# Gate logits computed in quarters on four 32-column tiles, and added by a second product

## The chip, the cores and the metric

One core of one Trainium2 chip. The metric is the device time of one execution in microseconds (us). The kernel before took 442.7 us in the median of 3 runs (439.44 to 444.29).

## The reference, cut to what matters

Retention attention over 4 batches, 8 heads, 576 positions and 64 columns a head gives x with 2304 tokens and 512 columns. A gate then picks one of 8 experts for each token, and a two-layer expert network with capacity 576 is applied.

```
scores = q @ k.T / sqrt(64);  ret = scores * gamma_h ** (i - j) for j <= i
x = (ret @ v), heads side by side                       # [2304, 512]
logits = x @ w_gate                                     # [2304, 8]
e = argmax(logits);  gate_w = softmax(logits)[e]
slot = how many earlier tokens chose e                  # kept if slot < 576
out = gate_w * relu(x @ w1[e]) @ w2[e]                  # kept tokens, else 0
```

The change is in the line `logits = x @ w_gate` only.

## The kernel before, in words

There are two stages. The first makes x, the logits and the table of slots; the second is the loop over the eight experts. The change touches only the first.

The first stage works on chunks of C = 96 tokens, NC = 6 to a batch, 24 in all. `n` is the number of a chunk, `b` its batch, `c` its place in the batch. The order on each engine is written out by hand, one program per engine with semaphores between them: `body(0)` is written out, batches 1 and 2 are a loop, `body(3)` is written out again (`by_batch`). Engines execute their own queue strictly in order.

TensorE, per chunk (function `batch`, line 528): `inter` (L441, the state times the scaled q, not for c = 0), `intra` (L451, v times the masked scores; waits for the mask), then `add_state` (L459, for c < 5) or, for c = 5, `make_map` of the batch before (L503); then `scores` of the next chunk (L427); at c = 1 `count_before` of the batch before (L487 to L492); then `turn_chunk` (L470, four transposes of x) and `gate_logits` (L477). `gate_logits` has turned x, 128 x 96, stationary and the gate weights, 128 x 8, moving, and adds four products, one for each 128 columns of x, in one PSUM tile of 96 x 8. `keep_warm` (L520) are products whose result is not used.

`inter`, `intra` and `add_state` write 64 columns of stationary operand to partitions 0 to 63 or 64 to 127 in turn; `scores` reads 64 partitions in turn. The turn and the gate products use the array whole.

VectorE, per chunk (line 884): `mask(n)` (L785, two operations on the scores of chunk n), `copy_logits(n-1)` (L789), and then, for the batch before: at c = 0 `pick_expert` (L810 to L820), at c = 1 `positions` (L847 to L851), which waits for `count_before`, at c = 2 `gate_parts` (L826 to L838), at c = 3, 4, 5 two `slots` each (L867), which `make_map` needs, and at c = 5 `take_map` (L858, L860). In batch 0 at c = 2 and 3 it does two `w_low` instead (L776).

ScalarE, per chunk (line 664): `copy_xT` (L656), the state copies (L675), at c = 2 and 3 of batch 0 two `w_high` (L651), `copy_x` (L662), and at c = 1 the exponential (L683). GpSimd scales q and k (L346, L351) and in the last batch clears three buffers (L358). SP issues all loads (L279, L280, L285, L295 to L304) and the stores of x (L313).

After the last chunk the logits of the last chunk are copied, and `pick_expert`, `positions`, `slots`, `gate_parts`, `make_map` and the gathers follow one another before the expert loop starts.

Of the kernel before, what the change touches and what calls it, by code (L numbers as in the profile page):

```python
# [19 lines left out]
BATCH, HEADS, SEQ, DH = 4, 8, 576, 64  # L20
# [36 lines left out]
K_IOTA = K_TP + NC * 3  # L57
K_ALL = K_IOTA + CAP


def shape_constants():

    gamma = 1.0 - 2.0 ** (-5.0 - np.arange(HEADS))
    pos = np.arange(SEQ).reshape(NC, C).T
    k = np.zeros((C, K_ALL), np.float64)
    row, col = np.arange(C)[:, None], np.arange(C)[None, :]
    head = 2 * np.arange(PAIRS)[None, :] + np.arange(2)[:, None]
    back = np.maximum(col - row, 0)
    k[:, K_MASK:K_DK] = np.where(
        (col >= row)[:, None, None, :], gamma[head][None, :, :, None] ** back[:, None, None, :], 0.0  # L70
    ).reshape(C, -1) / np.sqrt(DH)
    k[:, K_IOTA:K_ALL] = np.arange(CAP)
    k[:, K_DK:K_RANK] = (gamma ** -pos[:, :, None].astype(np.float64)).reshape(C, -1)
    k[:, K_RANK:K_UPPER] = np.tile(E - np.arange(E), NC)
    k[:, K_UPPER:K_ONES] = col > row
    k[:, K_ONES:K_TP] = 1
    tp = np.ones((C, NC, 3))
    tp[:, :, 0] = np.arange(NC)
    tp[:, :, 1] = np.arange(C)[:, None]
    k[:, K_TP:K_IOTA] = tp.reshape(C, -1)  # L80
    qd = gamma[head][:, None, :, None] ** np.arange(SEQ) / np.sqrt(DH)
    qd = np.broadcast_to(qd, (2, DH, PAIRS, SEQ)).reshape(128, PAIRS, SEQ)
    return k.astype(np.float32), np.ascontiguousarray(qd.astype(np.float32)), np.eye(128, dtype=np.float32)

# [26 lines left out]

def retention_moe(nc, qk, kv, w_gate, w1, w2, consts, qdecay, eye, out):
    f32, f32r, bf16, i32 = mybir.dt.float32, mybir.dt.float32r, mybir.dt.bfloat16, mybir.dt.int32
# [4 lines left out]
    with ExitStack() as ctx:  # L118
# [25 lines left out]
        with ExitStack() as one:  # L144
            def s1(name, shape, dt=f32):
                return sb(name, shape, dt, one)

            const = s1("const", [C, K_ALL])
            wg = s1("wg", [128, DC, E])
            qk_raw = s1("qk_raw", [128, 3, 2, PAIRS, C])  # L150
# [42 lines left out]
        state_ps = bank[6][:, 0:PAIRS * DH].rearrange("p (a n) -> p a n", a=PAIRS)  # L193
        logit_ps = bank[1][0:C, 0:E]

        M0 = WA
# [31 lines left out]
        x_turned = sem("x_turned")  # L228
        xT_copied = sem("xT_copied")
        logits_made = sem("logits_made")  # L230
        logits_copied = sem("logits_copied")
# [45 lines left out]
        def _(sp):  # L277
# [21 lines left out]
            sp.dma_start(ident[:, :], eye).then_inc(ident_in, 16)  # L299
            sp.dma_start(wg[:, :, :], w_gate.rearrange("(a p) e -> p a e", p=128)).then_inc(gate_in, 16)  # L300
            sp.dma_start(q_dec[:, :, :], qdecay).then_inc(q_dec_in, 16)
# [27 lines left out]
        @block.gpsimd  # L329
        def _(pool):  # L330
            pool.memset(zeros[:, :], 0.0).then_inc(zero_made, 1)
            pool.memset(state[:, :, :], 0.0).then_inc(zero_made, 1)
# [87 lines left out]
        def _(pe):  # L420
# [43 lines left out]
            def turn_chunk(n):  # L464
# [6 lines left out]
                last.then_inc(x_turned, 1)  # L471

            def gate_logits(n):

                wait(pe, logits_copied, n)
                for d in range(DC):
                    last = pe.matmul(logit_ps, xT[:, d, :], wg[:, d, :], start=(d == 0), stop=(d == DC - 1))  # L477
                last.then_inc(logits_made, 1)

# [48 lines left out]
            def batch(b, first, last):  # L528
                for c in range(NC):
                    n = b * NC + c  # L530
                    inter(b, c)
                    intra(b, c)
                    if c < NC - 1:
                        add_state(b, c)
                    elif not first:
                        make_map(b - 1)
                    if not (last and c == NC - 1):
                        scores(b + (c + 1) // NC, (c + 1) % NC)
                    if not first and c == 1:

                        count_before(b - 1)
                    if first and c == 0:
                        pe.wait_ge(ident_in, 16)
                        pe.wait_ge(gate_in, 16)
                    turn_chunk(n)
                    gate_logits(n)
            by_batch(pe, batch)
            keep_warm(2)
            count_before(BATCH - 1)
# [93 lines left out]
        def _(act):  # L643
# [10 lines left out]
            def copy_xT(n):  # L654
                act.wait_ge(x_made, n + 1)
                act.activation(xT[:, :, :], xT_ps, ACT.Copy).then_inc(xT_copied, 1)  # L656

            def copy_x(b, c):
                act.wait_ge(x_turned, b * NC + c + 1)

                wait(act, x_stored[c % 2], 16 * (b * NC // 2 + c // 2))
                act.activation(x_nat[:, c % 2, :], x_ps[0:C, :], ACT.Copy).then_inc(x_copied, 1)  # L662

            def batch(b, first, last):
                for c in range(NC):
# [11 lines left out]
                    if first and 1 < c < 4:  # L677
                        w_high(0, 2 * c - 4)
                        w_high(0, 2 * c - 3)
                    copy_x(b, c)  # L680
                    if not first and c == 1:
                        act.wait_ge(dif_made, b)
                        act.activation(l_exp[:, :, :], l_dif[:, :, :], ACT.Exp).then_inc(exp_made, 1)  # L683
# [368 lines left out]
```

## Time and profile before

| | us |
|---|---|
| median of 3 runs | 442.7 |
| the profiled execution | 443.09 |
| its span, first to last instruction | 441.1 |
| TensorE products busy | 385.3 |
| VectorE busy | 219.4 |
| ScalarE busy | 185.4 |
| GpSimd busy | 133.3 |
| mean granted TensorE clock | 0.927 |

A line of the profile names the source line, the engine, the operation, what it writes and reads, and a count; the times are start and length in us, or busy time in total and the mean length in ns of one. PE is TensorE, DVE VectorE, ACT ScalarE, POOL GpSimd, SPq the queue of SP. A float32 product appears as two passes, so four products are x8. Products overlap, so that the difference of two starts says more than a length. The idle time before an instruction stands in brackets, with what ended it.

### The profile page before, as it was taken

What the parts mean: (1) busy time and instruction counts of PE and PEld (TensorE: products, weight loads), DVE (VectorE), ACT (ScalarE), POOL (GpSimd) and SP (SyncE); (2) the same over time, 40 slices, a digit from 0 to 9 for tenths busy, and PEclk for the clock granted to TensorE, in tenths of its full rate; (3) what the DMA queues carried; (4) which work ended last, traced back from release to release, by engine and by line L of the source; (5) the groups of instructions that cost most, each with busy time, mean ns of one, the idle gap of its engine ahead of it and who ended that gap; (6) DMA issues with size and microseconds to landing.
All of it is one profiled execution on the core that took longest, in us unless ns stands there. A gap on an engine that the chain in (4) does not pass through costs nothing.

```text
span 441.1 us, 10744 instructions
## 1 busy us (share of the span) xinstructions
PE 385.3 (87%) x3553; PEld 354.4 (80%) x3554; DVE 219.4 (50%) x445; ACT 185.4 (42%) x367; POOL 133.3 (30%) x131
## 2 busy tenths in 40 slices
PE   7889999989988799769788997997998799899990
PEld 3879899879953699759778995996998799898980
DVE  2144665772772476246416552752754465654730
ACT  1243434323410365245325453643654455554730
POOL 1532344465203610620160036017006204204012
PEclk9997999986996999889988999999799599999997
DMA  8887988766898345424433443544444344452001
GB/s 270 236 272 236 328 241 248 210 201 194 280 312 257 107 158 162 137 96 145 169 111 115 143 143 116 190 146 131 165 144 142 125 163 143 135 172 78 7 0 47
DMA packets 26858, 73.60 MB, mean 167 GB/s; under 512 B 7050, under 2 KB 7178, under 8 KB 26704
## 3 DMA queue, kind: packets, MB, share of 16 engines
q1 hardware_dynamic: 20432, 63.77, 44.8%
q0 software_dynamic: 6400, 9.46, 7.0%
q8 instruction: 18, 0.29, 0.3%
q14 instruction: 8, 0.07, 0.0%
HBM read 64.81 MB, written 19.92 MB: 192 GB/s over the span
## 4 chain that ended last, share of the span: by engine, by line
PE 74%; issue 7%; DVE 6%; DMA 5%; another core or an unknown queue 3%; ACT 2%; SPq 1%; POOL 1%; POOLq 0%; ACTq 0%; DVEq 0%
PE bank L571 17%; PE bank L573 16%; PE bank L572 15%; PE bank L427 4%; PE bank L451 4%; PE bank L559 3%; PE bank L441 3%; PE bank L477 3%; PE bank L470 3%; PE bank L564 2%; PE bank L459 2%; DMA q_dec<-in_qdecay 2%; DMA qk_raw<-in_qk 2%; DVE at_slot L867 1%
## 5 line engine op out<-in xcount | busy, mean ns | idle before, releaser
L571 PE MATMUL bank<-m_hi,w_hi 128*128 x512 | 160.4, 313 | 15.3 <-ACT y_nat L694 8.2
L573 PE MATMUL bank<-m_lo,w_hi 128*128 x512 | 156.8, 306 | 5.8 <-issue 5.7
L572 PE MATMUL bank<-m_hi,w_lo 128*128 x512 | 157.5, 308 | 1.9 <-issue 1.9
L571 PEld LDWEIGHTS bank<-m_hi,w_hi 128*128 128x128 f32 x512 | 100.0, 195 | 23.9 <-issue 22.1
L776 DVE TENSOR_TENSOR w_lo<-w_raw,w_hi 128x512 fp32r<-128x512 f32 x128 | 89.9, 704 | 38.5 <-ACT w_hi L651 38.3
L572 PEld LDWEIGHTS bank<-m_hi,w_lo 128*128 128x128 f32 x512 | 100.4, 196 | 3.6 <-issue 3.4
L573 PEld LDWEIGHTS bank<-m_lo,w_hi 128*128 128x128 f32 x512 | 99.9, 195 | 3.7 <-issue 3.7
L368 POOL DMA_INDIRECT out<-y_nat,slot_row x40 | 42.6, 1066 | 197.7 <-ACTq L757 179.1
L651 ACT ACTIVATE w_hi<-w_raw 128x512 fp32r<-128x512 f32 x128 | 80.2, 628 | 25.0 <-PE bank L573 24.9
L953 DVE SCALAR_TENSOR_TENSOR m_lo<-bank,m_hi 128x384 fp32r<-128x384 f32 x64 | 35.5, 555 | 74.5 <-ACT m_hi L733 51.4
L733 ACT ACTIVATE m_hi<-bank 128x384 fp32r<-128x384 f32 x64 | 31.5, 492 | 75.5 <-PE bank L573 38.8
L362 POOL DMA_INDIRECT x_gat<-x_rows,slot_row x37 | 37.4, 1011 | 14.8 <-issue 9.8
L785 DVE TENSOR_TENSOR probs<-bank,const 96x384 f32<-96x384 f32 x48 | 24.4, 548 | 33.9 <-PE bank L427 33.5
L346 POOL TENSOR_TENSOR qs<-qk_raw,q_dec 128x384 f32<-128x384 f32 x20 | 20.8, 1042 | 42.0 <-DMA qk_raw<-in_qk 34.4
L656 ACT ACTIVATE xT<-bank 128x384 f32<-128x384 f32 x24 | 11.8, 491 | 51.0 <-PE bank L451 51.0
L351 POOL TENSOR_TENSOR k_sc<-kv_raw,const 96x512 f32<-96x512 f32 x20 | 21.2, 1060 | 27.7 <-DMA kv_raw<-in_kv 18.4
L451 PE MATMUL bank<-probs,kv_raw 96*64 96x96 f32 x384 | 23.7, 273 | 4.8 <-DVE probs L785 4.7
L949 DVE TENSOR_TENSOR m_lo<-bank,m_hi 128x512 f32 (+1 forms) x24 | 15.6, 686 | 24.5 <-ACT m_hi L690 18.2
L690 ACT ACTIVATE m_hi<-bank 128x512 f32 (+1 forms) x24 | 13.4, 598 | 33.8 <-issue 19.1
L713 ACT ACTIVATE y_sb<-bank 128x384 f32<-128x384 f32 x32 | 15.8, 492 | 25.1 <-PE bank L573 25.1
L427 PE MATMUL bank<-qk_raw 64*96 64x96 f32 x384 | 24.8, 275 | 0.6 <-DMA qk_raw<-in_qk 0.6
L451 PEld LDWEIGHTS bank<-probs,kv_raw 96*64 96x64 f32 x384 | 20.2, 155 | 6.0 <-issue 4.3
(87 smaller groups left out, 370.0 us busy)
## 6 DMA issues: line engine op xcount, KB each, us to landing
w_raw<-in_moe_w SPq DMA_DIRECT2D x64, 512.0 KB, 3.3
qk_raw<-in_qk SPq DMA_DIRECT2D x24, 384.0 KB, 3.8
kv_raw<-in_kv SPq DMA_DIRECT2D x24, 384.0 KB, 4.9
x_rows<-x_nat SPq DMA_DIRECT2D x24, 192.0 KB, 4.5
out<-zeros SPq DMA_DIRECT2D x12, 384.0 KB, 4.7
q_dec<-in_qdecay SPq DMA_DIRECT2D x1, 1152.0 KB, 8.0
out<-y_nat,slot_row POOLq DMA_INDIRECT x40
x_gat<-x_rows,slot_row POOLq DMA_INDIRECT x37
```

Source lines behind the costliest of these rows:

```text
L362: pool.indirect_dma_start(out=dst[:, g, :], out_offset=None, in_=x_rows[:, :], in_offset=bass.IndirectOffsetOnAxis(ap=slot_row[:, g, e:e + ...
L368: pool.indirect_dma_start(out=out[:, :], out_offset=bass.IndirectOffsetOnAxis(ap=slot_row[:, g, e:e + 1], axis=0), in_=y_nat[:, g, :], in_ ...
L427: last = pe.matmul(score_ps[0:C, u, p * C:(p + 1) * C], qk_raw[r, c % 3, 1, p, :], qk_raw[r, c % 3, 0, p, :], start=True, stop=True, skip_ ...
L451: last = pe.matmul(xT_ps[r, p, :], kv_raw[:, c % 3, 1, 2 * p + u, :], probs[:, u, p, :], start=(c == 0 and p == 0), stop=(p == PAIRS - 1), ...
L571: pe.matmul(dst, w_hi[:, s, i, :], hi[:, i, cols], start=(i == 0), stop=False)
L572: pe.matmul(dst, w_lo[:, s, i, :], hi[:, i, cols], start=False, stop=False)
L573: last = pe.matmul(dst, w_hi[:, s, i, :], lo[:, i, cols], start=False, stop=(i == K4 - 1))
L651: act.activation(w_hi[:, j % SLOTS], w_raw[j // 2][:, j % 2 * 512:j % 2 * 512 + 512].rearrange("p (k n) -> p k n", k=K4), ACT.Copy).then_i ...
L733: last = act.activation(m_hi[:, H0 + j, 0:WA], ring[j % SLOTS][:, 0:WA], ACT.Relu)
L776: dve.tensor_tensor(w_lo[:, j % SLOTS], w_raw[j // 2][:, j % 2 * 512:j % 2 * 512 + 512].rearrange("p (k n) -> p k n", k=K4), w_hi[:, j % S ...
L785: dve.tensor_tensor(probs[:, u], src, decay[:, u], ALU.mult).then_inc(masked, 1)
L953: return dve.scalar_tensor_tensor(out=m_lo[:, H0 + f, cols], in0=src, scalar=0.0, in1=m_hi[:, H0 + f, cols].bitcast(f32), op0=ALU.max, op1 ...
```

## The change

The gate weights become the stationary operand: `wg` is now [128, 4, 32], zero but for its first 8 columns. Each of the four 128-column parts of x has a product of its own, with turned x moving, that writes 32 partitions of bank 5: 4 x 32 x 96. ScalarE copies these to `lT`. A second product, with `lT` stationary and the 0/1 matrix `pick` (128 x 8) moving, adds the four quarters and turns them back: 96 x 8 in the same PSUM tile as before. It is issued one chunk later, after `intra` of the next chunk, and for the very last chunk after the loop. `copy_logits` on VectorE is not moved in its queue. `wg` is cleared by GpSimd before its load, for which SP waits, and `pick` is one more load.

```
+            sp.wait_ge(zero_made, 1)
+            sp.dma_start(wg[:, :, 0:E], w_gate.rearrange("(a p) e -> p a e", p=128)).then_inc(gate_in, 16)
+            sp.dma_start(quarters[:, :], pick).then_inc(gate_in, 16)
             sp.dma_start(q_dec[:, :, :], qdecay).then_inc(q_dec_in, 16)
...
+            pool.memset(wg[:, :, :], 0.0)
             pool.memset(zeros[:, :], 0.0).then_inc(zero_made, 1)
...
+            def gate_quarters(n):
+                wait(pe, lT_copied, n)
+                for d in range(DC):
+                    last = pe.matmul(lT_ps[d * Q:(d + 1) * Q, :], wg[:, d, :], xT[:, d, :], start=True, stop=True,
+                                     skip_group_check=True)
+                last.then_inc(lT_made, 1)
+
             def gate_logits(n):
+                pe.wait_ge(lT_copied, n + 1)
                 wait(pe, logits_copied, n)
-                for d in range(DC):
-                    last = pe.matmul(logit_ps, xT[:, d, :], wg[:, d, :], start=(d == 0), stop=(d == DC - 1))
-                last.then_inc(logits_made, 1)
+                pe.matmul(logit_ps, lT[:, :], quarters[:, :], start=True, stop=True).then_inc(logits_made, 1)
...
                     intra(b, c)
+                    if not (first and c == 0):
+                        gate_logits(n - 1)
...
                         pe.wait_ge(ident_in, 16)
-                        pe.wait_ge(gate_in, 16)
+                        pe.wait_ge(gate_in, 32)
                     turn_chunk(n)
-                    gate_logits(n)
+                    gate_quarters(n)
             by_batch(pe, batch)
+            gate_logits(BATCH * NC - 1)
...
+            def copy_quarters(n):
+                act.wait_ge(lT_made, n + 1)
+                wait(act, logits_made, n)
+                act.activation(lT[:, :], lT_ps, ACT.Copy).then_inc(lT_copied, 1)
...
                     copy_x(b, c)
+                    copy_quarters(n)
```

## Rows read from the trace of the kernel before

**Rows 1.** The page, part 1: busy us, share of the span and instructions.
```profile
PE 385.3 (87%) x3553; PEld 354.4 (80%) x3554; DVE 219.4 (50%) x445; ACT 185.4 (42%) x367; POOL 133.3 (30%) x131
```

**Rows 2.** Order of time, batch 1, c = 4 to batch 2, c = 0.
```profile
62.95 0.92 PE L427 MATMUL bank<-qk_raw 64*96 64x96 f32 x16
63.81 0.64 PE L470 MATMUL bank<-ident,xT 128*96 128x128 f32 x4
64.28 0.77 PE L477 MATMUL bank<-wg,xT 128*96 128x8 f32 x8
64.98 0.88 PE L441 MATMUL bank<-qs,state 128*64 128x96 f32 x16
65.09 0.16 DVE L789 COPY logits<-bank 96x8 f32<-96x8 f32 x1
65.17 0.94 DVE L867 TENSOR_SCALAR at_slot<-const,pos 96x576 bf16<-96x576 f32 x2
65.69 0.83 PE L451 MATMUL bank<-probs,kv_raw 96*64 96x96 f32 x16
66.36 1.14 PE L503 MATMUL bank<-at_slot,payload 96*48 96x384 bf16 x12
67.42 0.92 PE L427 MATMUL bank<-qk_raw 64*96 64x96 f32 x16
68.49 1.02 DVE L785 TENSOR_TENSOR probs<-bank,const 96x384 f32<-96x384 f32 x2
...
71.43 0.20 DVE L820 TENSOR_TENSOR onehot<-ranked,r_max 96x48 bf16<-96x48 f32 x1
```

**Rows 3.** Order of time, batch 2, c = 2 and 3.
```profile
77.37 0.23 ACT L683 ACTIVATE l_exp<-l_dif 96x48 f32<-96x48 f32 x1
...
78.30 0.15 DVE L789 COPY logits<-bank 96x8 f32<-96x8 f32 x1
...
78.44 0.88 PE L451 MATMUL bank<-probs,kv_raw 96*64 96x96 f32 x16 [0.18 <-DVE probs L785]
...
83.26 0.88 PE L451 MATMUL bank<-probs,kv_raw 96*64 96x96 f32 x16 [0.64 <-DVE probs L785]
```

**Rows 4.** Order of time, batch 3, `intra` of c = 2 and of c = 3.
```profile
110.65 0.88 PE L451 MATMUL bank<-probs,kv_raw 96*64 96x96 f32 x16 [0.33 <-DVE probs L785]
...
114.66 0.83 PE L451 MATMUL bank<-probs,kv_raw 96*64 96x96 f32 x16
```

**Rows 5.** Order of time, batch 1, scores for c = 3.
```profile
55.03 0.92 PE L427 MATMUL bank<-qk_raw 64*96 64x96 f32 x16 [0.62 <-DMA qk_raw<-in_qk]
```

**Rows 6.** Order of time, batch 2, c = 5.
```profile
90.72 3.89 DVE L867 TENSOR_SCALAR at_slot<-const,pos 96x576 bf16<-96x576 f32 x2
...
94.67 0.34 PE L503 MATMUL bank<-at_slot,payload 96*48 96x384 bf16 x2 [1.79 <-DVE at_slot L867]
```

**Rows 7.** Order of time, the last chunk.
```profile
124.32 0.64 PE L470 MATMUL bank<-ident,xT 128*96 128x128 f32 x4
...
125.00 0.59 ACT L662 ACTIVATE x_nat<-bank 96x512 f32<-96x512 f32 x1 [1.04 <-PE bank L470]
...
125.61 0.16 DVE L789 COPY logits<-bank 96x8 f32<-96x8 f32 x1 [0.25 <-PE bank L477]
```

**Rows 8.** Order of time, the start.
```profile
3.06 0.43 SPq L300 DMA_DIRECT2D wg<-in_moe_w_gate  x1
...
11.69 1.04 POOL L351 TENSOR_TENSOR k_sc<-kv_raw,const 96x512 f32<-96x512 f32 x1 [9.13 <-DMA q_dec<-in_qdecay]
```

**Rows 9.** Order of time, batch 0, c = 2 and 3.
```profile
26.16 1.15 ACT L651 ACTIVATE w_hi<-w_raw 128x512 fp32r<-128x512 f32 x2
...
30.25 0.88 PE L451 MATMUL bank<-probs,kv_raw 96*64 96x96 f32 x16 [2.09 <-DVE probs L785]
```

**Rows 10.** Stretches of time: engines' busy us, PEclk the granted clock, DMA share, GB/s.
```profile
97.00:107.00 10.00, 10.00 (x112) 9.51 (x114) 2.39 (x10) 2.41 (x7) 5.62 (x4) 0.51 0.69 213
```

More of the change, by code:

```diff
@@ L58 @@
 K_ALL = K_IOTA + CAP
+Q = 32
 def shape_constants():
@@ L82, in shape_constants @@
     qd = np.broadcast_to(qd, (2, DH, PAIRS, SEQ)).reshape(128, PAIRS, SEQ)
-    return k.astype(np.float32), np.ascontiguousarray(qd.astype(np.float32)), np.eye(128, dtype=np.float32)
+    pick = np.zeros((DC, Q, E), np.float32)
+    pick[:, :E] = np.eye(E)
+    pick = pick.reshape(128, E)
+    return k.astype(np.float32), pick, np.ascontiguousarray(qd.astype(np.float32)), np.eye(128, dtype=np.float32)
 def wait(eng, sem, value):
@@ L109, in by_count, with retention_moe @@
         by_count(eng, count, body, sizes[half:])
-def retention_moe(nc, qk, kv, w_gate, w1, w2, consts, qdecay, eye, out):
+def retention_moe(nc, qk, kv, w_gate, w1, w2, consts, pick, qdecay, eye, out):
     f32, f32r, bf16, i32 = mybir.dt.float32, mybir.dt.float32r, mybir.dt.bfloat16, mybir.dt.int32
@@ L148, in retention_moe @@
             const = s1("const", [C, K_ALL])
-            wg = s1("wg", [128, DC, E])
+            wg = s1("wg", [128, DC, Q])
+            lT = s1("lT", [128, C])
+            quarters = s1("quarters", [128, E])
             qk_raw = s1("qk_raw", [128, 3, 2, PAIRS, C])
@@ L194, in retention_moe @@
         logit_ps = bank[1][0:C, 0:E]
+        lT_ps = bank[5][:, 0:C]
         M0 = WA
@@ L229, in retention_moe @@
         xT_copied = sem("xT_copied")
+        lT_made = sem("lT_made")
+        lT_copied = sem("lT_copied")
         logits_made = sem("logits_made")
@@ L299, in _ @@
             sp.dma_start(ident[:, :], eye).then_inc(ident_in, 16)
-            sp.dma_start(wg[:, :, :], w_gate.rearrange("(a p) e -> p a e", p=128)).then_inc(gate_in, 16)
+            sp.wait_ge(zero_made, 1)
+            sp.dma_start(wg[:, :, 0:E], w_gate.rearrange("(a p) e -> p a e", p=128)).then_inc(gate_in, 16)
+            sp.dma_start(quarters[:, :], pick).then_inc(gate_in, 16)
             sp.dma_start(q_dec[:, :, :], qdecay).then_inc(q_dec_in, 16)
@@ L1039 @@
     nc = _bacc.Bacc("TRN2", target_bir_lowering=False, num_devices=1)
-    consts, qdecay, eye = shape_constants()
+    consts, pick, qdecay, eye = shape_constants()
     qk = np.stack([turned_heads(inputs["q"]), turned_heads(inputs["k"])], 3)
@@ L1043 @@
     laid = {**inputs, "qk": qk, "kv": kv, "moe_w1": by_columns(inputs["moe_w1"]), "moe_w2": by_columns(inputs["moe_w2"])}
-    given = [(n, np.ascontiguousarray(laid[n])) for n in _INS] + [("consts", consts), ("qdecay", qdecay), ("eye", eye)]
+    given = [(n, np.ascontiguousarray(laid[n])) for n in _INS] + [("consts", consts), ("pick", pick), ("qdecay", qdecay), ("eye", eye)]
     arrays, args = {}, []
```

## The prediction

> **What bounds the kernel now.** I read the page first: TensorE is busy for 87% of the span [rows 1]. The change touches only the first stage, before the expert loop, so I then read the order of work there, chunk by chunk. A chunk in mid-batch is a closed cycle on TensorE: scores start at 62.95, turn at 63.81, gate products at 64.28, `inter` at 64.98, `intra` at 65.69 [rows 2]. Between products it does not idle, so what is taken from that cycle is gained, as long as nothing else is late. From here on I is the start of `intra` of a chunk, and all prices are start to start.
>
> What else is nearly late is VectorE. `mask(n)` takes 1.02 us and may start only when the scores are done; `intra(n)` waits for it. In the same queue sit `copy_logits`, `slots`, `gate_parts` and `positions`. In three places of a batch the mask, not TensorE, decides: at c = 2, behind `positions`, which waits for `count_before` (`intra` at 78.44, idle 0.18); at c = 3, behind `gate_parts` (`intra` at 83.26, idle 0.64) [rows 3]; and at c = 0, behind `make_map` and `take_map` (mask at 68.49) [rows 2]. VectorE has 50% busy time, but that average says nothing at these three places.
>
> **The change, TensorE's part.** Removed: four products with turned x stationary, 8 passes (a float32 product is two), 64.28 to 64.98 = 0.70 us [rows 2]. Added instead: 8 passes with 96 columns moving, on four 32-column tiles. The trace has no 32-column tile. Nearest is `intra`, 16 passes of 96 columns on two 64-column tiles in 0.67 us (65.69 to 66.36), 0.042 a pass; `inter`, the same 16 passes but right after whole-array products, takes 0.71 [rows 2]. So a change of tiling costs something, at least 0.04. If four tiles overlap twice as well as two, the passes are 8 x 0.021 = 0.17; if no better than two, 0.34. With two changes of tiling around them (0.04 to 0.2 in all, see below) the bounds are 0.21 and 0.53. I take 0.30, near the low end, because the pairs in the trace overlap fully. TensorE saves 0.40.
>
> Then `gate_logits(n-1)`, 2 whole-array passes, goes between `intra` and the state products, both tiled. Low bound: 2/8 of 0.70 = 0.18. High bound: the scores, 16 passes of 96 columns between work of other tilings, take 0.86 (62.95 to 63.81) against the 0.67 of `intra` [rows 2]; the 0.19 more is my price of going into another tiling and out, and doubled it gives 0.55. I take 0.18 + 0.22 = 0.40. So TensorE's own cycle comes out even: 0.40 saved, 0.40 added. The Trainium skill (TensorEngine Tiling, Key Properties) says that changing the tiling mode drains TensorE, which speaks against this change; its table there allows up to 4x for four column tiles. By the 4x alone, with no drain, the two parts would cost the two low ends and the cycle would be some 0.3 us shorter; with the drain it is even, which is how I read the rows.
>
> **VectorE's part, the dearer one.** Before, the products of chunk n-1 were done before `intra(n)` began, and `copy_logits(n-1)` followed the mask at once: 78.30 with `intra` at 78.44 [rows 3], 65.09 with `intra` at 65.69 [rows 2]. Now `gate_logits(n-1)` stands behind `intra(n)`, which waits for mask(n). So VectorE must stand still from its mask until `intra` and the new product are through: I + 0.67 + 0.40 + 0.11 = I + 1.18 (the 0.11 is what the copy at 65.09 trails the `inter` at 64.98 by [rows 2]). All that is queued behind that copy moves with it:
>
> - c = 3 and 4: two `slots` of 0.94 together [rows 2] end at I + 2.2, and the next mask can't start before the scores end at about I + 2.6. Nothing lost.
> - c = 0: `pick_expert` ended at 71.63, which is 2.06 after `intra` [rows 2] (the mask ended at 69.51, so I = 69.57). Moved by 1.19 it ends at I + 3.25; the next mask must start by I + 2.9 to be no brake. I take **+0.3** once: batch 1 is waiting for loads soon after, and in batch 3 TensorE is at its slow clock and has cover.
> - c = 1 to c = 2: the chain goes `intra`, product, state, scores, `count_before`, `positions`, mask. The 0.40 of the product is on it, the saved 0.40 comes after it and becomes idle time. 3 batches x 0.4 = **+1.2**.
> - c = 2 to c = 3: the copy moves from I - 0.14 to I + 1.18, and `gate_parts` and the mask with it. Batch 2 was already bound there: +1.3. Batch 3 (`intra` 110.65 to 114.66, about a normal cycle [rows 4]) has 0.1 of cover: +1.2. Batch 1 waits there for a load (idle 0.62 until 55.03 [rows 5]): 0. Together **+2.5**.
> - c = 5: both `slots` are needed by `make_map`. Before they were done at 65.17 + 0.94 = 66.11, ahead of the map products at 66.36; now at I + 2.2 = 67.9. The last map product then starts at I + 2.3 and the scores at I + 2.5, against 67.42 = I + 1.73 [rows 2]: +0.8, and `take_map` and the next mask are behind it, so the saved 0.40 is no help. In batch 3 the last turn is as late. 3 x 0.8 = **+2.4**. In batch 2 the pair of `slots` took 3.89 instead of 0.94, and TensorE stood 1.79 us [rows 6]. By the row, the pair only shifts, +0.8. The Trainium skill (SBUF, SBUF: two separate sides) says that VectorE and GpSimd lock a shared pair of ports for a whole instruction; by that rule the moved pair would meet GpSimd's clearing and scaling from their start and the term would be nearer 1.2. I keep 0.8.
> - The end: before, the last logits were copied 1.29 us after the turn started (124.32 to 125.61). Now ScalarE first copies x (125.00, 0.59 long [rows 7]), then the quarters: a copy of 96x48 takes 0.23 [rows 3], that of 96x512 0.59, so for 96 columns about 0.27; then the product and its latency, about 0.4. That is 1.95: **+0.65**.
>
> ScalarE's new copy is elsewhere hidden: it follows `copy_x` and ends some 1.3 us after the turn starts, while the next `copy_xT` comes at about 2.7 and the new product, which waits for it, at about 2.6. If that cover were gone each chunk would pay up to 0.27.
>
> **Start and first batch.** SP issues one more transfer ahead of q_dec, at 0.43 as for `wg`, and GpSimd's first scaling at 11.69 waits for q_dec [rows 8]. If the landing is set by bytes ahead of it the delay is 0, if by the issue 0.43; GpSimd's clearing of `wg` ahead of `zeros` is a small part of a microsecond and SP's new wait for it comes long after. I take **+0.4**. The transfer of `pick` (4 KB) and the wider stride of `wg` weigh nothing. At c = 2 and 3 of the first batch ScalarE splits weights after the state copies (26.16), VectorE follows, and TensorE stands 2.09 until 30.25 [rows 9]. The product delays the state by 0.4; the second time the slower clock gives some cover: **+0.7**. Of all this the 0.62 at 55.03 [rows 5] absorbs **-0.6**.
>
> Sum: 0.4 + 0.7 - 0.6 + 0.3 + 1.2 + 2.5 + 2.4 + 0.65 = 7.55. The profiled execution took 443.09 us (span 441.1), 0.4 over the median of the runs, 442.7. 443.1 + 7.5 = **450.6**. From the expert loop on nothing is changed; it only starts later.
>
> **Rivals.**
> 1. *TensorE's prices are at their low ends* (0.21 and 0.18). Some 10 chunks that no mask bounds gain 0.3 each (-3.1), the c = 1 term falls to 0.5 and the c = 2 term by 0.4: about 446.5, within 1%. For it: pairs of tiles overlap fully. Against: `inter` and the scores are dearer than `intra` for as many passes.
> 2. *VectorE's waits are covered*, because its shifted operations meet fewer of GpSimd's (such a meeting cost 3 us [rows 6]), and TensorE's saving of up to 0.3 x 24 reaches the end: 436 to 438, faster. This is the other side. It decides if the masks of c = 2 and 3 are done in time, for which `gate_parts` would have to shrink by over 1.3 us.
> 3. *Four tiles overlap no better than two*: 0.53 for the quarters, +0.23 in each of some 12 chunks, 2.8 more: 453.4.
> 4. *The clock falls once more.* After the stall to 94.67 [rows 6] the granted clock was 0.51 over 97 to 107 us [rows 10], the 1.2 GHz level of the two. The idle 0.64 before 83.26 becomes about 1.9. One more such stretch of 10 us costs nearly half of it, 4.7: over 455.
>
> **How the numbers follow.** Chances: forecast (448 to 452.5) 0.44, rival 1 0.22, rival 2 0.06, rival 3 0.13, rival 4 0.15. About 1%, 4.4 us, can be told from no change. Slower than 447.1: forecast, 3 and 4, less a little of the forecast's low tail: 0.69. Faster than 438.3: 0.06. Between: 0.25. The range leaves out rival 2 and the far end of rival 4: 445 to 456.5.
>
> **What would show it.** In the changed trace: `copy_logits` starts over 1 us after the start of `intra` in every chunk, with VectorE idle before it; `intra` to state products grows from 0.67 to 1.07; turn to `inter` shrinks from 1.17 to about 0.8; idle before `intra` at c = 2 and c = 3 grows to about 0.6 and 1.9; `make_map` stands for its last `slots` in all three batches. I am wrong if `copy_logits` doesn't move, if the new product takes under 0.2, or if the first gather after the stage starts less than 3 us later.

## The result, and the profile after

The changed kernel took 453.12 us in the median of 4 runs (451.34 to 454.79), the kernel before 441.47 (439.44 to 444.29) beside it: a ratio of 1.026, interval 1.018 to 1.034. Forecast were 450.6, slower, and a range of 445 to 456.5. Some executions of a kernel are over 1.5% longer than its fastest; medians and ranges here and below hold them, ratios leave them out. The profiled execution took 454.5, its span 452.7 against 441.1, at a mean granted clock of 0.926 against 0.927. Line numbers from here on are those of the changed kernel: `scores` L439, `inter` L453, `intra` L463, state L471, turn L482, quarters L489, the new 0/1 product L498, `make_map` L523, mask L815, `copy_logits` L819, `slots` L897. Where a run has other numbers, it says so.

The page, part 1 and the group of `intra` in part 5 (busy, mean ns, then idle before and its cause):

```profile
PE 385.4 (85%) x3601; PEld 341.8 (76%) x3602; DVE 217.7 (48%) x445; ACT 188.9 (42%) x391; POOL 134.1 (30%) x132
L463 PE MATMUL bank<-probs,kv_raw 96*64 96x96 f32 x384 | 21.7, 257 | 12.1 <-DVE probs L815 12.1
```

TensorE has the same busy time as before [rows 1], so the 11.6 us are idle time or fall between products, and the second row says where most of the idle time is: `intra` stands 12.1 us for the mask. Before it was 4.8.

Order of time, batch 1 c = 5 to batch 2 c = 0 (start, length, engine, line, in brackets the idle time before), the answer to [rows 2]:

```profile
68.23 0.64 PE L482 MATMUL bank<-ident,xT 128*96 128x128 f32 x4
68.81 0.37 PE L489 MATMUL bank<-xT,wg 128*32 128x96 f32 x8
69.11 0.88 PE L453 MATMUL bank<-qs,state 128*64 128x96 f32 x16
69.82 0.83 PE L463 MATMUL bank<-probs,kv_raw 96*64 96x96 f32 x16
70.58 0.34 PE L498 MATMUL bank<-quarters,lT 128*96 128x8 f32 x2
70.85 1.52 PE L523 MATMUL bank<-at_slot,payload 96*48 96x384 bf16 x12
70.95 0.16 DVE L819 COPY logits<-bank 96x8 f32<-96x8 f32 x1 [1.59 <-PE bank L498]
...
74.45 0.88 PE L463 MATMUL bank<-probs,kv_raw 96*64 96x96 f32 x16 [0.35 <-DVE probs L815]
```

The copy starts 1.13 us after `intra`, where before it started 0.60 ahead of it, and VectorE stood 1.59 for it. On TensorE the quarters take 0.30 (68.81 to 69.11) where the four products took 0.70. The turn before them takes 0.58 instead of 0.47. From `intra` to whatever follows there are 1.03 us instead of 0.67.

Order of time, batch 2, c = 2 to 4, the answer to [rows 3]:

```profile
83.94 0.88 PE L463 MATMUL bank<-probs,kv_raw 96*64 96x96 f32 x16 [0.58 <-DVE probs L815]
...
85.13 0.16 DVE L819 COPY logits<-bank 96x8 f32<-96x8 f32 x1 [1.24 <-PE bank L498]
...
89.06 1.01 DVE L815 TENSOR_TENSOR probs<-bank,const 96x384 f32<-96x384 f32 x2
90.12 0.88 PE L463 MATMUL bank<-probs,kv_raw 96*64 96x96 f32 x16 [1.88 <-DVE probs L815]
...
91.81 1.56 PE L439 MATMUL bank<-qk_raw 64*96 64x96 f32 x16
...
95.74 0.83 PE L463 MATMUL bank<-probs,kv_raw 96*64 96x96 f32 x16
```

This is the heart of it. The copy is late, `gate_parts` behind it is late, the mask of c = 3 starts at 89.06, and TensorE idles 1.88 where it idled 0.64. Then comes something that the mask does not explain: c = 3 to c = 4 takes 5.62 us instead of 4.02, with no idle time, and the scores take 1.56 for 0.92. The windows (per engine busy time and count, then granted clock, DMA share, GB/s) show the clock at its 1.2 GHz level from 1 to 2 us after the end of each of the two stalls at c = 3 (at 60.13 and 90.12):

```profile
61.00:64.60 3.60, 3.60 (x40) 3.12 (x38) 1.71 (x5) 1.25 (x3) 0.99 (x1) 0.53 0.27 89
91.90:95.30 3.40, 3.40 (x34) 2.57 (x36) 1.44 (x3) 1.52 (x4) 1.20 (x1) 0.50 0.01 2
```

Batch 1, c = 3, had idle time before the scores for a load [rows 5], and none before `intra`. Now `intra` waits for the mask too. Order of time with GpSimd's scaling (POOL) between VectorE's small operations of `gate_parts` (L856 to L868):

```profile
55.25 0.16 DVE L819 COPY logits<-bank 96x8 f32<-96x8 f32 x1 [1.24 <-PE bank L498]
...
55.73 1.04 POOL L363 TENSOR_TENSOR k_sc<-kv_raw,const 96x512 f32<-96x512 f32 x1
55.99 0.82 DVE L861 CAST kinds<-gate 96x6 bf16<-96x6 f32 x1
...
57.88 1.27 DVE L868 TENSOR_TENSOR payload<-kinds,onehot 96x288 bf16<-96x288 bf16 x1
...
59.07 1.01 DVE L815 TENSOR_TENSOR probs<-bank,const 96x384 f32<-96x384 f32 x2
...
60.13 0.88 PE L463 MATMUL bank<-probs,kv_raw 96*64 96x96 f32 x16 [1.77 <-DVE probs L815]
```

The cast of 96x6 elements takes 0.82 where it overlaps a scaling, and the payload product 1.27; in the same place before they took 0.18 and 0.46. From the copy to the mask there are 3.82 us here.

Batch 2, c = 5, the answer to [rows 6], and the last chunk and first gather, to [rows 7]:

```profile
101.03 3.19 DVE L897 TENSOR_SCALAR at_slot<-const,pos 96x576 bf16<-96x576 f32 x2
...
103.12 0.34 PE L523 MATMUL bank<-at_slot,payload 96*48 96x384 bf16 x2 [1.45 <-DVE at_slot L897]
...
135.00 0.64 PE L482 MATMUL bank<-ident,xT 128*96 128x128 f32 x4
...
136.46 0.33 PE L498 MATMUL bank<-quarters,lT 128*96 128x8 f32 x2 [0.52 <-ACT lT L685]
...
136.83 0.16 DVE L819 COPY logits<-bank 96x8 f32<-96x8 f32 x1 [0.80 <-PE bank L498]
...
148.79 1.21 POOL L374 DMA_INDIRECT y_nat<-x_rows,slot_row  x1 [20.44 <-issue]
```

The map products stand 1.45 for their `slots`. At the end the 0/1 product waits for ScalarE's copy of the quarters, and the last logits are copied 1.83 after the turn instead of 1.29. The first gather of the second stage started at 137.89 before, and starts at 148.79 now, so the stage that the change touches holds 10.9 of the 11.6 us.

### The profile page after: what moved, and what is told of

Same layout as the page of the kernel before. It is cut to its first block, busy times and chain, and to the rows that moved or that the text cites. A ratio compares the mean times of both kernels' runs of the same rounds, so it can differ in the third digit from the quotient of the medians.

```text
span 452.7 us, 10912 instructions
## 1 busy us (share of the span) xinstructions
PE 385.4 (85%) x3601; PEld 341.8 (76%) x3602; DVE 217.7 (48%) x445; ACT 188.9 (42%) x391; POOL 134.1 (30%) x132
## 4 chain that ended last, share of the span: by engine, by line
PE 73%; DVE 9%; issue 7%; another core or an unknown queue 3%; DMA 3%; ACT 2%; SPq 1%; POOL 1%; POOLq 0%; ACTq 0%; DVEq 0%
PE bank L594 17%; PE bank L596 16%; PE bank L595 15%; PE bank L463 4%; PE bank L439 4%; PE bank L471 3%; PE bank L582 3%; PE bank L453 2%; PE bank L482 2%; PE bank L587 2%; DVE probs L815 2%; DMA q_dec<-in_qdecay 2%; DVE at_slot L897 2%; PE bank L498 1%
## 5 line engine op out<-in xcount | busy, mean ns | idle before, releaser
L815 DVE TENSOR_TENSOR probs<-bank,const 96x384 f32<-96x384 f32 x48 | 24.4, 547 | 23.0 <-PE bank L439 22.5
L463 PE MATMUL bank<-probs,kv_raw 96*64 96x96 f32 x384 | 21.7, 257 | 12.1 <-DVE probs L815 12.1
L363 POOL TENSOR_TENSOR k_sc<-kv_raw,const 96x512 f32<-96x512 f32 x20 | 21.3, 1064 | 31.5 <-DMA kv_raw<-in_kv 21.1
L463 PEld LDWEIGHTS bank<-probs,kv_raw 96*64 96x64 f32 x384 | 18.2, 143 | 14.4 <-issue 7.8
L691 ACT ACTIVATE x_nat<-bank 96x512 f32<-96x512 f32 x24 | 14.2, 592 | 30.3 <-PE bank L482 30.2
```

The lines of the kernel that those rows point to most:

```text
L363: pool.tensor_tensor(k_sc[:, c % 2], kv_raw[:, c % 3, 0], decay, ALU.mult).then_inc(k_scaled, 1)
L463: last = pe.matmul(xT_ps[r, p, :], kv_raw[:, c % 3, 1, 2 * p + u, :], probs[:, u, p, :], start=(c == 0 and p == 0), stop=(p == PAIRS - 1), ...
L815: dve.tensor_tensor(probs[:, u], src, decay[:, u], ALU.mult).then_inc(masked, 1)
```

## The experiments

My theory: the loss is VectorE's. Its copy stands for a product that comes after `intra`, and everything queued behind is late. Rival A: the whole-array product between tiled ones is what costs. Rival B: the clock, which falls after the stalls, holds most of it. A "step" below is the time between the starts of `intra` of two chunks, as its difference from the kernel before (batches 1, 2, 3 in turn). Beside e1 to e4 the kernel before took 439.59 (435.54 to 453.48, 13 runs).

**e1: the copy moved behind VectorE's other work of the chunk** (`pick_expert`, `gate_parts`, `slots`), but for c = 0, where `pick_expert` needs it.

```
-                    if not (first and c == 0):
-                        copy_logits(n - 1, (c - 1) % NC)
                     if not first and c == 0:
+                        copy_logits(n - 1, (c - 1) % NC)
...
+                    if c > 0:
+                        copy_logits(n - 1, (c - 1) % NC)
```

> The change whole, but on VectorE the copy of the logits of chunk n-1 stands behind the other work of chunk n (behind positions, gate_parts, slots), except at c = 0, where pick_expert needs it. TensorE's and ScalarE's order is that of the change. Theory A (VectorE's queue waits for the product and carries the delay into the mask): the steps to c = 3 (1.4 each) and from c = 5 to c = 0 (0.75 to 1.0 each) fall back to about 0.1, and the slow-clock stretches behind the stall at c = 3 go: 443 to 446. Rival B (the cost is TensorE's own: two changes of tiling around the product): at most 1 us better than the change, above 451.

Measured: 441.92 (441.39 to 442.99), ratio 1.013, interval 1.006 to 1.020. Order of time, batch 2, c = 2 and 3:

```profile
78.65 0.88 PE L463 MATMUL bank<-probs,kv_raw 96*64 96x96 f32 x16 [0.50 <-DVE probs L815]
79.46 0.34 PE L498 MATMUL bank<-quarters,lT 128*96 128x8 f32 x2
...
81.94 0.15 DVE L819 COPY logits<-bank 96x8 f32<-96x8 f32 x1
...
83.08 0.88 PE L463 MATMUL bank<-probs,kv_raw 96*64 96x96 f32 x16
```

The product is where it was, only the copy gave way, and `intra` of c = 3 has no idle time before it: step c = 2 to 3 is +0.14, -0.40, +0.11 against +1.37, +1.36, +1.43 in the change, c = 3 to 4 +0.16, +0.11, +0.11 against +1.64, +1.60, +0.16. So by the ratios (1.013 against 1.026) the order in VectorE's queue holds about half of the loss, clock included; the intervals just meet, so the half is rough. The rest stays without it: c = 1 to 2 (+0.47, +0.43), `make_map` (+0.38, +0.47), +0.11 in a quiet chunk, the start and the end. The two profiles alone would mislead here: e1's has its first gather at 136.46, ahead of the 137.89 before, since the slow stretch of batch 3 [rows 10] is missing in it (c = 0 to 1 and c = 1 to 2: -2.44 and -0.76).

**e2: the kernel before, with VectorE's wait alone.** TensorE's program is that of the kernel before.

```
-            def copy_logits(n, c):
+            def copy_logits(n, c, behind=True):
+                if behind:
+                    dve.wait_ge(x_made, n + 2)
                 dve.wait_ge(logits_made, n + 1)
```

> The kernel before, products untouched, with one wait added: VectorE's copy of the logits of chunk n-1 also waits until intra of chunk n is done, as it must in the change. Theory A: TensorE gets no new work, yet the masks at c = 3 and at c = 0 are late by about 1.0 and 0.5 a batch, and the clock may fall behind the first: 446 to 450. Rival B (TensorE's tiling changes are the cost): 441 to 442, no change.

Measured: 453.22 (448.69 to 458.25), ratio 1.035, interval 1.019 to 1.051. That is more than I had expected, and no less than the whole change. Order of time, batch 2, c = 2 and 3 (`intra` is L451, the mask L785, the copy L791):

```profile
86.94 0.88 PE L451 MATMUL bank<-probs,kv_raw 96*64 96x96 f32 x16 [0.18 <-DVE probs L785]
87.86 0.16 DVE L791 COPY logits<-bank 96x8 f32<-96x8 f32 x1 [0.98 <-PE bank L451]
...
91.71 1.01 DVE L785 TENSOR_TENSOR probs<-bank,const 96x384 f32<-96x384 f32 x2
92.77 1.52 PE L451 MATMUL bank<-probs,kv_raw 96*64 96x96 f32 x16 [1.65 <-DVE probs L785]
```

The wait alone makes the same late mask (steps c = 2 to 3: +1.29, +1.01, +1.96) and a loss after it as in the change (c = 3 to 4: +2.47, +1.56, +1.62); quiet chunks at the full clock are unchanged. Rival A falls as the main cause: here is no new product. The ratio is not VectorE's share of the change, though. The profiled execution is the longest of the four (458.25), and much of it is the clock: the granted clock is 0.55 over 61 to 72.5 us, behind the stall of batch 1, and 0.50 over 106.5 to 120, behind that of `make_map` in batch 2. The mean granted clock of the other three is low too, 0.912 to 0.919, against 0.930 to 0.949 in the shorter runs of the kernel before beside it.

**e3: the 0/1 product beside the turn, one chunk later still.** The product of chunk n-1 stands between turn and quarters of chunk n, next to other whole-array work; the copy on VectorE is that of chunk n-2, long done when it is reached; `pick_expert` moves to c = 1.

```
                     intra(b, c)
-                    if not (first and c == 0):
-                        gate_logits(n - 1)
...
                     turn_chunk(n)
+                    if not (first and c == 0):
+                        gate_logits(n - 1)
                     gate_quarters(n)
...
-                    if not (first and c == 0):
-                        copy_logits(n - 1, (c - 1) % NC)
+                    if not (first and c < 2):
+                        copy_logits(n - 2, (c - 2) % NC)
```

> The change, with the 0/1 product of chunk n-1 issued right after the turn of chunk n, next to whole-array work, and its copy on VectorE behind the mask of chunk n+1; pick_expert moves to c = 1. Theory A: no stall of VectorE, and the product costs TensorE about 0.2 instead of 0.36: 1 to 3 us under the run with the later copy, 441 to 444. Rival B alone: the tiling changes go too, so it would also be fast, but the run with the later copy would not.

Measured: 434.35 (430.56 to 436.78, 10 runs), ratio 0.991, interval 0.985 to 0.997: better than expected, and a little faster than before. A quiet chunk is 0.21 shorter. With `pick_expert` at c = 1 the step c = 1 to 2 is dearer, +1.38 and +1.39, and in batch 2 a stall of 1.59 at c = 3 and a slow stretch behind it cost +0.75 and +1.31. In this profile the largest gain is in batch 2, c = 5: the step to c = 0 is 2.03 shorter, and the two after it, which before lay at the 1.2 GHz level [rows 10], 3.54 and 1.21. Another 4.3 us come from the first batch, where the kernel before had a mean granted clock of 0.52 over 31.5 to 38.5 us and e3 one of 1.00; that the edit did this isn't shown.

Order of time, batch 2, c = 5 of e3:

```profile
89.14 0.94 DVE L897 TENSOR_SCALAR at_slot<-const,pos 96x576 bf16<-96x576 f32 x2
...
89.91 1.06 POOL L363 TENSOR_TENSOR k_sc<-kv_raw,const 96x512 f32<-96x512 f32 x1 [6.14 <-DMA kv_raw<-in_kv]
```

The pair of `slots` takes 0.94 instead of 3.89 [rows 6], since it starts 0.77 ahead of GpSimd's scaling and ends as that has hardly begun; before it started 0.20 ahead of it (90.72 and 90.92). The start of the pair relative to GpSimd's work decides that, as rival 2 of the prediction had it. In the profiles of e3, e8 and e9 the pair starts 0.70 to 0.86 ahead of that scaling and takes 0.94; in the other eleven it starts at most 0.41 ahead, or behind, and takes 3.19 to 4.70.

**e4: the stall at c = 3 filled with 7 unused products.** They go to free columns of bank 4 between `inter` and `intra` in batches 1 to 3, while x is being accumulated in the others. The output of this kernel is another, so x, and with it the load of the experts, can't be taken as the same: only the first stage is read.

```
+                    if not first and c == 3:
+                        for _ in range(7):
+                            pe.matmul(bank[4][0:C, 384:512], zeros[:, 0:C], zeros[:, 0:128], start=True, stop=True,
+                                      skip_group_check=True)
```

> The change, with seven unused products (1.5 us) put between inter and intra at c = 3 of batches 1 to 3, where TensorE idles about 1.9 us. They fill idle time only. If the steps of 1.6 from c = 3 to c = 4 in batches 1 and 2 are the slow clock that follows the idle time, they go and the time is 449 to 451; if they have another cause, nothing changes: 453.

Measured: 446.16 (441.58 to 450.9), a time that is not to be compared. Steps c = 3 to 4: +0.16, +0.11, +0.16 instead of +1.64, +1.60, +0.16.

**e5: the same with bank 1**, which holds the logits and is free once they are copied; all outputs are computed.

```
+                    if not first and c == 3:
+                        pe.wait_ge(logits_copied, n - 1)
+                        for _ in range(2):
+                            pe.matmul(bank[1][0:C, 128:512], zeros[:, 0:C], zeros[:, 0:384], start=True, stop=True,
+                                      skip_group_check=True)
```

> The change, with two unused products of 384 columns (about 1.3 us) between inter and intra at c = 3 of batches 1 to 3, written to free columns of bank 1, so that the result is that of the change. Theory (the 1.6 us more from c = 3 to c = 4 are the slow clock that follows 1.9 us of idle TensorE): those steps fall to about 0.1, the time lies 2 to 4 us under the change's: 449 to 451, or a ratio of about 1.02 to the kernel before. If the clock isn't the cause: 1.026 again.

Measured: 451.29 (450.19 to 452.07), ratio 1.018, interval 1.009 to 1.026; the kernel before 443.62 beside it. Order of time, batch 2, c = 3 and 4 (the unused products are L555, the mask is L820):

```profile
86.97 1.53 PE L555 MATMUL bank<-zeros 96*96 96x384 f32 x4
88.95 0.88 PE L463 MATMUL bank<-probs,kv_raw 96*64 96x96 f32 x16 [0.45 <-DVE probs L820]
...
90.64 0.92 PE L439 MATMUL bank<-qk_raw 64*96 64x96 f32 x16
```

The mask is as late (step c = 2 to 3: +0.98, +1.38, +1.67), but TensorE does not stand for all of it, the scores take 0.92 again, and c = 3 to 4 is +0.16, +0.11, +0.16. So the slow step after the stall is the clock's, and comes from the idle time. It is worth about 3 us of the profiled 11.6 (1.48 + 1.49, the differences of the two steps). The median doesn't separate it: the intervals of 1.018 and 1.026 overlap. Rival B has a share, not most. Nor does each such stall bring the clock down: from batch 1 on TensorE stood for 1.5 to 2.8 us 17 times in the 14 profiles, and 14 times the granted clock was at its lower level within 3 us of the end of the idle time, 3 times it stayed at 1.00. In e4 and e5, with the stall filled at six places, it fell at none of them.

**e6 and e10: the kernel before with one whole-array product more behind `intra`**, 8 columns of zeros (e6 one run, e10 four). **e7 and e11: the same on a 64-column tile.** They measure the disputed price by itself.

```
                     intra(b, c)
+                    pe.matmul(bank[5][0:C, 0:E], zeros[:, 0:C], zeros[:, 0:E], start=True, stop=True,
+                              skip_group_check=True)
```

```
                     intra(b, c)
+                    pe.matmul(bank[5][0:64, 0:E], zeros[:, 0:64], zeros[:, 0:E], start=True, stop=True,
+                              skip_group_check=True)
```

> The kernel before with one unused whole-array product (96 stationary columns, 8 moving, two passes) behind intra in each chunk; nothing waits for it. Theory: what follows intra starts 0.36 later as in the change, 0.19 of it for passes and the rest for leaving the tiling and coming back. If the change of tiling is free: 0.17 to 0.2.

> The same with the unused product on a 64-column tile like its neighbours. Theory (the tiling change is the price): under 0.12 per chunk. If a small product costs what it costs whatever its tile: 0.36 again.

Measured: 482.46 and 433.97, one run each. Those times ask to be repeated:

> The kernel before with one unused whole-array product behind intra, timed. Single run: 482 us, with a granted clock of 0.5 in stretches where TensorE had no idle time. If that stretch is a rare event: 445 to 450 in most runs (0.41 a chunk, 24 chunks, less cover). If it belongs to this mix of products: above 460 again.

> The kernel before with the unused product on a 64-column tile, timed. 0.11 a chunk: within 1% of the kernel before. If the single run of 434 was more than the spread of the clock: below it.

Measured: 467.06 (446.31 to 473.81) and 450.82 (443.99 to 453.69), 4 runs each, beside 442.46 (437.33 to 447.96) of the kernel before. No ratio is given, since the executions of one kernel differ by more than its effect, with their mean granted clock (0.862 to 0.957 in e10). e11 was to stay within 1% of the kernel before and, by the medians, is 1.9% over it. The order of time in a quiet chunk is plain in all four. First e10, then e11 (the added product is L533, the other lines are those of the kernel before):

```profile
63.89 0.83 PE L451 MATMUL bank<-probs,kv_raw 96*64 96x96 f32 x16
64.65 0.34 PE L533 MATMUL bank<-zeros 96*96 96x8 f32 x2
64.92 0.69 PE L459 MATMUL bank<-kv_raw,k_sc 96*64 96x64 f32 x16
```

```profile
63.02 0.83 PE L451 MATMUL bank<-probs,kv_raw 96*64 96x96 f32 x16
63.68 0.17 PE L533 MATMUL bank<-zeros 96*64 96x8 f32 x1
63.77 0.66 PE L459 MATMUL bank<-kv_raw,k_sc 96*64 96x64 f32 x15
```

The whole-array product between tiled ones lengthens a quiet chunk by 0.41, the same product on a tile by 0.11. The same two passes beside other whole-array work cost 0.19 (e8, below). So 0.22 to 0.30 of the 0.41 is the passage between tilings. This agrees with the drain of the Trainium skill (TensorEngine Tiling, Key Properties), a page that gives no duration. But 0.41 in each of 24 chunks is 9.8 us, and can't explain 467. A window of e10 shows what does (columns as above):

```profile
102.00:157.00 55.00, 54.86 (x466) 45.94 (x466) 17.90 (x65) 10.68 (x25) 9.63 (x9) 0.50 0.64 197
```

For 55 us TensorE ran at its 1.2 GHz level though it was busy for 54.86 of them. In e6 such a stretch lasted from 113.4 to 181.7. In e11 it lasted 13.7, about as in e2, which has no product more (13.5); in e7 there was none of that length. Why the clock stays down with the engine busy is left open. That the whole-array product causes it isn't shown, since one of the four runs of e10 took 446.31 at 0.957; but four of the five executions with it took over 465, and none of the five with the tiled one over 454.

**e8: e3 with `pick_expert` back at c = 0**: there alone the 0/1 product stays behind `intra`, and VectorE copies both chunks' logits there and none at c = 1. The edit on TensorE, against e3:

```
                     intra(b, c)
+                    if not first and c == 0:
+                        gate_logits(n - 1)
...
                     turn_chunk(n)
-                    if not (first and c == 0):
+                    if c > 0:
                         gate_logits(n - 1)
```

> The run with the product at the turn, but at c = 0 the product of the chunk before stands behind intra as in the change, and pick_expert is back at c = 0. Theory: in the run with pick_expert at c = 1 the step from c = 1 to c = 2 was 1.4, since pick_expert and positions follow each other ahead of a mask; it falls to about 0.1 to 0.4, c = 0 costs 0.36 more, so 2 to 3 us less than that run: a ratio of about 0.985.

Measured: 434.11 (432.20 to 437.49), ratio 0.979, interval 0.971 to 0.987; the kernel before 443.62 beside it. It beats both kernels. A quiet chunk in order of time:

```profile
62.73 0.64 PE L482 MATMUL bank<-ident,xT 128*96 128x128 f32 x4
63.21 0.26 PE L498 MATMUL bank<-quarters,lT 128*96 128x8 f32 x2
63.40 0.37 PE L489 MATMUL bank<-xT,wg 128*32 128x96 f32 x8
63.70 0.88 PE L453 MATMUL bank<-qs,state 128*64 128x96 f32 x16
```

The 0/1 product takes 0.19 beside the turn (63.21 to 63.40) where it took 0.36 between tiled products, and the turn is back at 0.48 (62.73 to 63.21). The cycle is 3.76 instead of 3.97. The step c = 1 to 2 is +0.33 and +0.05 in batches 1 and 2, so the dear place of e3 is gone there; c = 0 to 1, with the product behind `intra`, is +0.42 and +0.90. As in e3, the `slots` of batch 2, c = 5 take 0.94 and the slow stretch behind them doesn't come (steps -2.03, -3.23). In batch 3 an operation of `positions` of 0.20 took 1.45 beside GpSimd's work, `intra` of c = 2 stood 1.55, and a slow stretch followed (c = 2 to 3: +1.28).

**e9: e8 with the load of `pick` issued last** of the first loads, behind the constant tables, on a semaphore of its own, to take SP's extra issue from ahead of q_dec. Against e8, on SP:

```
-            sp.dma_start(quarters[:, :], pick).then_inc(gate_in, 16)
             sp.dma_start(q_dec[:, :, :], qdecay).then_inc(q_dec_in, 16)
...
+            sp.dma_start(quarters[:, :], pick).then_inc(pick_in, 16)
```

> The run with the product at the turn and pick_expert at c = 0, with the load of the 0/1 matrix issued last of the first loads, so that q_dec is issued 0.55 us earlier. If the start is set by the issue of q_dec: the first scaling of GpSimd starts up to 0.5 earlier and the time is 0 to 0.5 us less, too little for the total to show. If by the bytes ahead of it: no change.

Measured: 438.25 (432.49 to 441.77, 10 runs), ratio 0.988, interval 0.982 to 0.993, no better than e8. GpSimd's first scaling, which waits for q_dec, started at 12.27; in kernels that issue their first loads as the change does it started at 12.94 (e8), 12.92 (e12), 11.57 (e3), 11.00 (e1) and 13.57 (e5), and in e2, which issues them as the kernel before, at 12.58. The 0.5 at stake is smaller than that scatter: inconclusive.

**e12: the change again**, on the chip of e9 to e11.

> The change as it is, on the chip of these runs, for the comparison with the run with the product at the turn: 2.6% over the kernel before.

Measured: 451.53 (450.58 to 456.84), ratio 1.028, interval 1.015 to 1.040. The first result stands. The clock's share moves: here c = 3 to 4 of batch 1 was +3.02 (clock 0.50 from 60.7 to 67.5), that of batch 2 only +0.11, though TensorE had stood longer there than in the first profile:

```profile
91.81 0.88 PE L463 MATMUL bank<-probs,kv_raw 96*64 96x96 f32 x16 [1.95 <-DVE probs L815]
```

The granted clock was 1.00 from there to 95.8. And c = 2 to 3 of batch 1 was +2.39. Its order of time shows why:

```profile
55.40 0.93 DVE L862 TENSOR_TENSOR gate<-gate,kinds 96x6 f32<-96x6 f32 x1
...
56.72 1.00 POOL L358 TENSOR_TENSOR qs<-qk_raw,q_dec 128x384 f32<-128x384 f32 x1 [0.41 <-DMA qk_raw<-in_qk]
56.79 0.96 DVE L865 CAST kinds<-chunk_no 96x6 bf16<-96x6 f32 x1
...
57.78 0.96 DVE L866 TENSOR_SCALAR chunk_no<-chunk_no 96x6 f32<-96x6 f32 x1
```

Three of VectorE's small operations (0.93, 0.96, 0.96) are held by GpSimd's scalings, of which one (at 56.72) starts when a load lands. From copy to mask there are 4.84 us, 1.02 more than in the first profile of the change, and the step is 1.02 dearer.

Not each operation is held. In the first 160 us of the 14 profiles, 91 small ones (casts, tensor-scalar operations, and operations with two operands in SBUF, the memory in which tiles like `gate` lie) began more than 0.3 us before the end of a scaling, and each ended 0.02 to 0.07 after that end. The reciprocal (5 cases), the reductions (35) and the copy of the logits out of PSUM, where the products land (67), took their usual 0.15 to 0.20 beside a scaling, and the mask, whose scores lie in PSUM, was not held either. So it is a few known operations of `gate_parts`, `pick_expert` and `positions`, and `slots`, whose place has to be watched.

## Why the prediction was right, and where it was too small

The verdict and its main mechanism held. The closeness of the time is in part luck: 450.6 is 2.5 short of the 453.12 measured, but it stood on the profiled 443.09, and against the 441.47 measured beside the change the loss is 11.65 where 7.5 were forecast. What it named as its marks came: the copy 1.13 after `intra` ("over 1"), `intra` to state 1.03 (1.07), turn to `inter` 0.88 (0.8), idle before `intra` at c = 2 and 3 of batch 2 0.58 and 1.88 (0.6 and 1.9), `make_map` late in all three batches. e2 makes the c = 3 term with the wait alone, e1 takes it away. Rivals 1, 2 and 3 did not happen: the quarters took the 0.30 assumed and the product 0.36. Rival 4, given 0.15, happened in part, in stretches of 3.5 us and not of 10.

The sum was 7.55. Read from the two profiles, by the starts of `intra` and for the last chunk by turn and copy:

| term | predicted | measured |
|---|---|---|
| start and first batch | 1.1 | 0.39 |
| absorbed by the load at 55.03 | -0.6 | 0 |
| c = 0 to 1, batches 1 and 2 | 0.3 | 0.27 |
| c = 1 to 2 | 1.2 | 0.96 (batches 1 and 2) |
| c = 2 to 3 | 2.5 | 4.16 |
| quiet chunks | 0 | 0.52 (4 of 0.12 to 0.16) |
| c = 5, `make_map` | 2.4 | 2.50 |
| end | 0.65 | 0.54 |
| clock: c = 3 to 4 of batches 1 and 2; c = 0 to 2 of batch 3 | 0 | 1.88 |
| sum | 7.55 | 11.22 |

- **The step "batch 1 waits there for a load: 0"** failed, and with it the -0.6. The copy moved by 1.33 (I - 0.14 to I + 1.19), as said. Before, VectorE stood 0.66 for the scores ahead of that mask, and `intra` began at 57.76 where the mask would have let it at 57.06 (from a mask's start to an `intra` that waits for it there are 1.07), so the cover of the shift was 1.36 and the term would have been 0. But `gate_parts` took 1.40 more, since it met GpSimd's scaling in two places: 1.33 + 1.40 - 0.66 - 0.70 = 1.37, which is the step measured. I had let rival 2 have VectorE's operations meet fewer of GpSimd's when shifted; the sum had no term for their meeting more. And the idle 0.62 [rows 5] is part of that same cover: I used it twice, for the mask and as an absorber of 0.6. The two make 2.0 of the missing 3.7. In batches 2 and 3, where `gate_parts` took about as long as before, 1.3 and 1.2 were forecast and 1.36 and 1.43 measured.
- **The clock** was put among the rivals with a price of 4.7 for a stretch. It came after the stalls of 1.77 and 1.88: the two steps cost 3.24 together, and 1.36 came back in batch 3, where the kernel before had its own slow stretch [rows 10] and the changed one a later one. e5, which fills the stall, shows that the 3.24 is the clock's (but for 0.27, which stays). It belonged in the sum with a chance: the trace of before had a slow stretch behind a stall of 1.79 [rows 6], and I had just forecast an idle time of 1.9. But e12 had none behind its 1.95.
- **Quiet chunks** were to come out even. The 0.40 saved and the 0.40 added were right (0.40 and 0.36), but the turn, whole-array work ahead of 32-column tiles, takes 0.11 more, and state to scores 0.05. In e8, where the 0/1 product stands between turn and quarters, the turn is not longer.
- **The tiling rule.** The sum with the drain of the Trainium skill (TensorEngine Tiling, Key Properties) left TensorE's cycle even, the 4x of that page's table of speedups alone would have made it 0.3 shorter. The trace says 0.11 longer: the drain is there, by e8, e10 and e11 too. The 4x can't be read from 8 passes in 0.30 against 16 in 0.67 of `intra`, which is nearly the same a pass. But the single starts show that the four tiles do overlap: four passes start at 68.81 to 68.83 and the next four 0.11 later, where `intra` starts two passes each 0.08. That is 0.22 for the eight instead of 0.33. But the first four start 0.20 after the last transposition, which in the turn itself are 0.11 apart, and `inter` starts 0.18 after the second four: the two passages, about 0.08 each, eat the saving.
- **The port rule.** The term of batch 2, c = 5 was 0.8 by the row and nearer 1.2 by the Trainium skill (SBUF, SBUF: two separate sides). Measured is 1.00, with a pair of 3.19 instead of 3.89 [rows 6], so GpSimd was met again but for less long. It decides between neither. The rule itself agrees with the rows: a cast on 96x6 elements takes 0.82 to 0.97 instead of 0.18 where a scaling of GpSimd runs beside it. e3 and e8, where the pair misses that work and takes 0.94, say more: the step there is 2.03 shorter, without the clock behind it.
- **The start.** I had 0.4 for the later q_dec. GpSimd's first scaling began 1.1 later (12.78 for 11.69), but in kernels with the same first loads it began anywhere between 11.00 and 13.57, so this isn't shown to be the edit's. The 0.39 of the table is the net of steps from -0.86 (the first `intra`, 9.18 for 10.03) to +1.30 (c = 0 to 1), at clock levels that fall in different places in the two profiles; it confirms neither the 0.4 nor the 0.7.

What stays open: how much of the 11 us the clock holds on average (3.2 in one profile, 3.1 in another, in different places, 0 after c = 3 in e5), and how much of the lead of e3 and e8 over the kernel before is the change itself and how much the clock that it happens to leave up.

## What to carry to other kernels

When a product moves behind a later step, look first at the engine that reads it: in a queue written out by hand the reader's wait carries everything behind it, and at a place where it was 0.6 us late already it pays all of it. Small VectorE operations that are moved can also meet GpSimd's long ones: look at what runs there at the new place. A small whole-array product belongs beside other whole-array work, and a result that nobody needs soon may be read one round later, so that no engine stands for it. Where a forecast has TensorE stand for nearly 2 us and the trace shows a slow stretch behind a stall of that size, the clock belongs in the sum, as a chance: here it fell behind 14 of 17.

## What the runs showed of the hardware

- A float32 product of 8 columns costs 0.41 us of a chunk as a whole-array product between 64-column tiles, 0.11 on such a tile, and 0.19 start to start beside whole-array transposes.
- One scaling of GpSimd (1.04 us) holds a cast, a tensor-scalar operation or one with two operands in SBUF of VectorE (0.18 us) until its own end, in 91 cases of 91; it holds no reduction, no reciprocal and nothing that reads PSUM beside it. Three such made `gate_parts` 2.4 us longer than where none was met (4.84 from copy to mask, against 2.4 for the same operations before).
- Idle times of 1.77 and 1.88 us were followed, 1 to 2 us after their end, by 3.4 to 3.6 us at a granted clock of 0.50 to 0.53. Unused products in their place kept it up. One of 1.95 (e12) was followed by the full clock.
- Four products on four 32-column tiles start within 0.02 us of each other, and the next four 0.11 later.
- In e10 the granted clock was 0.50 for 55 us with TensorE busy all the time. The Trainium skill (TensorE: Matmul & The Clock Gate, Part 1) says that activity releases the throttle, but warns too that the clock has been seen stuck low for long, at another level than this one. These runs show a case where for long it was not released.
